# Two pieces of attention work put behind the same block of matmuls: the places of the attention work in a fused kernel

**Trace summary.** The page is one execution under the profiler, slowest core; times in us unless marked ns, Lnnn a source line. Parts: engine busy times, 40 slices in busy tenths (PEclk is TensorE's granted clock), DMA queues, the critical chain, the costliest instruction groups (busy, mean ns, idle before and its releaser), DMA issues.

```text
span 871.4 us, 19290 instructions
## 1 busy us (share of the span) xinstructions
PE 853.6 (98%) x8254; PEld 824.5 (95%) x8254; DVE 527.6 (61%) x1100; ACT 324.9 (37%) x567; POOL 282.2 (32%) x291
## 2 busy tenths in 40 slices
PE   7998999999999999999999999999999999999997
PEld 6798999999999999999999999999999999999997
DVE  7793728546437517607607616739877867768762
ACT  3452323223213213303313212236366656555732
POOL 2362523515305404604514412230233324232301
PEclk9999999999999999999999999999999999999999
DMA  9731212203102202202111000094667757666720
GB/s 329 276 123 52 66 46 74 85 7 92 60 1 84 83 1 75 70 23 75 56 37 38 2 1 28 1 393 148 229 260 278 286 203 301 245 269 240 315 91 23
DMA packets 24567, 110.32 MB, mean 127 GB/s; under 512 B 3528, under 2 KB 12380, under 8 KB 19618
## 3 DMA queue, kind: packets, MB, share of 16 engines
q1 hardware_dynamic: 20370, 98.06, 30.5%
q0 software_dynamic: 3968, 10.84, 3.3%
q10 hardware_dynamic: 144, 0.20, 0.1%
HBM read 99.62 MB, written 10.83 MB: 127 GB/s over the span
## 4 chain that ended last, share of the span: by engine, by line
PE 75%; DVE 5%; DMA 2%; issue 0%; SPq 0%; ACT 0%; POOL 0%; POOLq 0%
PE bank L527 28%; PE bank L1307 13%; PE bank L565 13%; PE bank L1264 9%; PE bank L1283 3%; PE bank L415 2%; DMA w_raw<-w 2%; PE bank L458 1%; PE bank L453 1%; DVE w_lo L1553 1%; PE bank L1244 1%; DVE w_lo L1559 1%; PE bank L423 1%; PE bank L444 1%; DVE eh_lo L1572 1%; PE bank L1292 1%
## 5 line engine op out<-in xcount | busy, mean ns | idle before, releaser
L527 PE MATMUL bank<-xnt_hi,wgv_hi 128*128 128x384 f32 (+1 forms) x648 | 211.8, 327 | 1.9 <-DVE xnt_lo L742 1.3
L527 PE MATMUL bank<-xnt_hi,wgv_lo 128*128 128x384 f32 (+1 forms) x648 | 205.8, 318 | 0.0
L527 PE MATMUL bank<-xnt_lo,wgv_hi 128*128 128x384 f32 (+1 forms) x648 | 205.4, 317 | 0.0
L904 POOL TENSOR_TENSOR hid_lo<-h,hid_hi 128x384 fp32r<-128x384 f32 (+1 forms) x108 | 106.1, 987 | 300.1 <-ACT hid_hi L639 300.1
L823 DVE TENSOR_TENSOR sig<-bank,sig 128x384 f32<-128x384 f32 (+1 forms) x108 | 54.7, 507 | 178.1 <-ACT sig L643 175.1
L527 PEld LDWEIGHTS bank<-xnt_hi,wgv_hi 128*128 128x128 f32 x648 | 122.4, 189 | 5.8 <-DVE xnt_lo L742 1.5
L527 PEld LDWEIGHTS bank<-xnt_lo,wgv_hi 128*128 128x128 f32 x648 | 122.6, 189 | 0.0
L527 PEld LDWEIGHTS bank<-xnt_hi,wgv_lo 128*128 128x128 f32 x648 | 122.4, 189 | 0.0
L1669 POOL DMA_INDIRECT out<-ey,row_token x31 | 42.0, 1355 | 204.9 <-DVE ey L1588 193.3
L643 ACT ACTIVATE sig<-bank 128x384 f32<-128x384 f32 (+1 forms) x108 | 49.3, 456 | 150.2 <-PE bank L527 150.1
L565 PE MATMUL bank<-wo_hi,hid_hi 128*128 128x400 f32 x288 | 100.3, 348 | 3.0 <-POOL hid_lo L904 2.9
(11 more groups left out here) (203 smaller groups left out, 1581.9 us busy)
## 6 DMA issues: line engine op xcount, KB each, us to landing
w_raw<-w SPq DMA_DIRECT2D x38, 1536.0 KB, 9.3
unit<-qka SPq DMA_DIRECT2D x22, 768.0 KB, 4.6
x_rows<-y SPq DMA_DIRECT2D x24, 192.5 KB, 2.8
vals<-v SPq DMA_DIRECT2D x24, 192.0 KB, 2.6
turned_too<-wo_turned SPq DMA_DIRECT2D x3, 576.0 KB, 7.5
landing<-wg SPq DMA_DIRECT2D x2, 768.0 KB, 9.5
landing<-wv SPq DMA_DIRECT2D x2, 768.0 KB, 9.4
land_d<-wo SPq DMA_DIRECT2D x2, 576.0 KB, 3.8
```

What stands on the lines that cost most here:

```text
L527: mm = pe.matmul(gv_bank(k)[w][:, cols], wp[:, w, k, kc, :], xp[:, h, kc, cols], start=(kc == 0 and n == 0), stop=(kc == KC - 1 and n == 2))
L904: pool.tensor_tensor(hidden(hid_lo, i)[:, k, cols], h32[:, k % 2, cols], hidden(hid_hi, i)[:, k, cols].bitcast(F32), ALU.subtract)\
```

**Timings so far.**

| | before |
|---|---|
| time, median of 3 (lowest to highest), us | 874.14 (873.79 to 875.96) |
| the profiled execution's own time, us | 873.22 |
| its span, us | 871.4 |
| granted TensorE clock, mean | 0.997 |
| PE busy | 853.6 us (98%), 8254 matmuls |
| DVE busy | 527.6 us (61%) |
| ACT busy | 324.9 us (37%) |
| POOL busy | 282.2 us (32%) |
| PE's share of the chain that ended last | 75% |
| L527, the gv matmuls, in that chain | 28% |

**Computes.**

```python
# attention with a decaying state, batch 4, 8 heads, 768 positions, head size 48
state = alpha[:, :, t, :, None] * state + einsum('bhd,bhe->bhde', k[:, :, t], v[:, :, t])
y[:, :, t] = einsum('bhd,bhde->bhe', q[:, :, t], state)
# x: (3072, 384)
xn = x / sqrt(mean(x * x) + 1e-6) * rms_g
g, val = xn @ w_gate, xn @ w_val            # (3072, 1536)
x1 = (g * sigmoid(g) * val) @ w_out         # (3072, 384)
# then top-1 routing over 8 experts: relu(x1 @ w1[e]) @ w2[e], scaled by two gates
```

**Modification.** The table of places is another, and it may hold two entries for one place, so a list stands behind each k. Where a TURN and the next unit's SCORES share a place, each engine does its part of TURN first. Step 0 keeps its six places; step 1 has five in place of six; steps 2 to 7 have seven in place of nine. Step 8 has none. No operation is added or taken away.

```diff
             if i == 0:
                 at = ((2, 4, 6), (7, 9, 11))
             elif SIZES[i + 1] == 2:
-                at = ((1, 3, 5), (7, 9, 11))
+                at = ((1, 3, 6), (6, 8, 11))
             elif SIZES[i] == 2:
-                at = ((0, 1, 3), (4, 5, 7), (8, 9, 11))
+                at = ((0, 2, 4), (4, 6, 8), (8, 9, 11))
             else:
-                at = ((1, 2, 3), (5, 6, 7), (9, 10, 11))
-            return {k: (units_ahead(i)[n], stage) for n, ks in enumerate(at) for stage, k in enumerate(ks)}
+                at = ((1, 3, 5), (5, 7, 9), (9, 10, 11))
+            found = {}
+            for n, ks in enumerate(at):
+                for stage, k in enumerate(ks):
+                    found.setdefault(k, []).append((units_ahead(i)[n], stage))
+            return found
```

On each of the four engines:

```diff
-                if k in STAGES[i]:
-                    (b, c), stage = STAGES[i][k]
+                for (b, c), stage in STAGES[i].get(k, ()):
                     if stage == SCORES:
...
```

**Forecast.** TensorE was taken as the bound of the nine steps; 13 visits fewer at 0.19 us gave 2.5 us, less a quarter for new seams 1.9 us, so 872.2 us, range 870.2 to 874.3.

**Effect.** Change in run time: -0.17%.

In 20 runs of each kernel the changed kernel took 872.93 us in the median (871.04 to 875.52) and the kernel before 875.03 us (873.58 to 875.96). The ratio is 0.9983, with a 95% interval from 0.9975 to 0.9991: 0.8 to 2.2 us faster. The profiled execution itself took 874.45 us at a granted clock of 0.993; the one of before took 873.22 us at 0.997.

A forecast was written before the change was run, and what follows sets the result against it.

The forecast's parts named there:

- The bound of the steps: In the nine steps TensorE is the bound; its gv matmuls waited for VectorE's h only 0.6 us in all, twice.
- 13 visits fewer x 0.19 us = 2.5 us, cut to 1.9: Steps 1 to 7: each visit loses TensorE 0.19 us in two seams; a quarter off for new seams leaves 1.9 us.
- The other engines at the shared place: Masking (1.29 us) plus TURN's transposes, copy and subtraction, about 0.5 us each, still fit within the 3.1 us gv block.
- The way to a slower kernel: h some 0.3 us late at 13 places: 3.9 us lost against 1.9 gained, 876.1 us; slower by over 0.3% had 0.10.

**Why the range held and the reason did not.**

The prediction was 872.2 us, within 870.2 to 874.3, and the median was 872.93 us, 0.17% (0.09 to 0.25) below before. The time was met, by luck: the loss that the prediction removed is not there, and the gain came from waits that it had put at nothing. The range also held the 874.14 us of the kernel before, so a change worth nothing would have met it too. Of the 2.10 us between the two medians the steps of the profiled executions account for 1.29.

Some words first. The first two layers run in nine steps, each of twelve gv blocks and then the projection by `w_out`. A wide step has gv blocks (the 18 matmuls of the gate and value layers) of 384 columns, a narrow one (steps 1 and 2) of 256. h is what VectorE makes of a block, and GpSimd makes the low half of the hidden rows (hid_lo) from it. SCORES, VALUES and TURN are the three pieces of the next units' attention, TURN turns the normed rows (xn), and a visit is TensorE's way from gv matmuls into such a piece and back.

**The bound of the steps.** The prediction took TensorE for the bound of all nine steps. That was right for the wide ones: from first gv matmul to first gv matmul they take 68.58 to 68.66 us with either table. It was read too widely. That its gv matmuls waited for h only 0.6 us in all was taken to say that nothing was to be had from the waits. One of these two waits stood in step 2. Another loss was listed under the projection as 0.2 us behind GpSimd's hid_lo, though the projection of step 1 started 0.49 us later than it did once hid_lo was in time, because the three transposes and the wait overlap in the records. The distance between starts (0.85 us between the last gv matmul and the first of the projection, against 0.36) showed what the list of waits hid.

**The step that failed: 13 visits fewer x 0.19 us = 2.5 us, cut to 1.9.** The prediction took every visit to lose 0.19 us on the way in and out, and the change makes 13 visits fewer. The 0.19 us was the sum of two offsets between recorded starts, 0.10 us into the scores matmuls and 0.09 out of the transposes. Neither is a fixed price of a visit. A place with both pieces cost 2.02 us, and the two apart 0.33 + 1.68 us. With the new table in the five wide steps alone, ten visits fewer, the kernel took 0.9997 (0.9989 to 1.0006) of the time before, and none of these steps changed by 0.03 us. With the transposes of a unit taken apart, so that each wide step had four visits more, a step grew by 0.03 to 0.05 us. So a visit costs its own matmuls and at most some 0.01 us beside them. The Trainium skill states what would explain it, for matmuls in a row and with no word on a change of their kind (TensorE: Matmul & The Clock Gate, "Step-by-step: what each phase is for"): the draining of one matmul overlaps the filling of the next, as that one is queued already. The trace agrees as far as it goes, with 0.115 us for a transposition between gv matmuls and 0.11 for each of three in a row.

**The main cause of the gain: more room between the pieces in the two narrow steps.** With the new table in steps 1 and 2 alone, these took 46.31 and 50.87 us as in the changed kernel (46.31 and 50.88), against 46.78 and 51.66 before. In the changed kernel that is 1.25 us, and all that the steps gained but 0.04 us.
In step 1 (0.47 us) the last VALUES moved from block 9 to block 8. Before, GpSimd made the queries' product of the next unit, 1.3 us, ahead of the low half of block 9's hidden rows; that made h of block 11 and the projection late. With the old table and only the order of these two operations turned round, step 1 took 46.31 us: the whole gain of that step. With the last unit moved and no place shared it took 46.31 too. So sharing has no part in it.
In step 2 (0.78 us) h of block 2 was late for block 4, and the visit at block 3 cost 0.90 us in place of 0.33, since VectorE had the choice of experts, SCORES and VALUES in blocks 0 and 1, of 2.2 us each. The change puts the first VALUES a block later. That VectorE's work held it up is shown by a run with the old table in which the choice, its sigmoids and the gate's scale stood some blocks later: that visit cost 0.33 us. The step as a whole lost by it, because the store that waits for the scale held up the next unit's load. Another 0.41 us of step 2 is a stall in VALUES of block 5 that the profile puts down to no one; it was there in all three kernels that had the old table and the old place of the choice in step 2, at 0.41, 0.63 and 1.25 us, and in none of the others. It is measured, not explained; in the three, and in no other, a load of 768 KB still had over a microsecond to run when TensorE came to that point. The two come to 0.98 us; the two shared places cost 2.06 and 2.00 us against 2.01 for TURN and SCORES apart, so sharing gains nothing here either; and 0.11 us was given back where step 2 goes into its projection, with VALUES at block 9 in both tables (0.68 us from the last gv matmul before, 0.79 after).

**The other engines at the shared place.** The prediction had them keep up there. That was right: VectorE's masking of the scores, in step 5, was over about 2 us before the gv block behind it ended.

**The way to a slower kernel** that the prediction named, h late by 0.3 us at each shared place, did not come. A near relative did, where TURN was put one block behind VALUES so as to share no place: TensorE waited for xn in three places, 2.6 us in all, and the kernel took 1.0035 (1.0022 to 1.0048) of the time before. One block was too little where VALUES had moved onto the block in which VectorE also scales the gates, or onto block 2 of a narrow step. This is the use of sharing: it gives TURN a second block of distance.

**The span of the profiled execution.** It hides the gain: the span after is 1.2 us longer, 872.6 against 871.4, although step 8 begins 1.45 us earlier. From step 8 on the profiled run after had two stretches of 3.4 us at half clock, one in the gv matmuls of step 8 and one in the expert stage, that the one before did not have; the others of the same kernel ranged from 871.04 us at a granted clock of 0.998 to 875.51 at 0.991.

**What to carry to other kernels.**

Before you count on fewer switches between kinds of matmuls, add up a visit from one steady start to another, on both sides, and compare the merged with the parts: offsets between recorded starts are not losses. Where small pieces of work are spread behind blocks of a long loop, look first at the shortest blocks, and ask of each engine what it does in the two blocks before a result is needed; the order of two operations on an engine that is 32% busy was worth 0.47 us here. And with gains this small, compare stage by stage between fixed points of two traces, since one stretch at half clock in the last part (1.1 us) hides most of what the change gains.

**What the runs showed of the hardware.**

**The clock of TensorE falls with no wait of TensorE ahead of it.** In the profiled execution of the changed kernel it fell to half (granted clock 0.50 from 560.4 us) behind a run of 21 matmuls of 6 columns that began at 557.92 us, and again (from 621.9 us) behind 24 matmuls of 26 columns that began at 619.21. All through the first of them TensorE counted as busy and its clock was whole:

```profile
557.80:560.10 2.30, 2.30 (x23) 2.30 (x21) 2.14 (x4) 0.00 (x0) 0.78 (x1) 1.00 0.00 0
```

The same two runs of small matmuls in the profiled execution of before were not followed by it (granted clock 1.00 from 561.0 to 564.5 and from 618.0 to 626.0 us). Of the eight traces three had such a fall within 1 us of the end of the first run and seven within 1 us of the end of the second. So the same code draws it in one execution and not in another, and the times of the changed kernel spread over 4.5 us. Why is open. The Trainium skill (TensorE: Matmul & The Clock Gate, "Why this matters for your kernels") advises to leave no long idle gap between bursts of matmuls; the records, in which the ends of matmuls are modelled, show none here, and the clock fell none the less.

**A transposition of 128 columns in 32-bit between 384-column matmuls costs 0.115 us** (in step 5 of the kernel with TURN taken apart: 336.78 - 336.32 - 0.345), a third of what three in a row cost (0.33 us). The change of kind adds at most some 0.01 us.
